# Raw first weights of the experts loaded through SyncE's hardware queue instead of GpSimd's software queue

**Trace summary.** One profiled execution on the slowest core, in us unless ns is written; L12 is line 12 of the kernel. 1 busy time (PEld: TensorE's weight loads), 2 busy tenths in 40 slices (PEclk: granted clock), 3 DMA queues, 4 the chain that ended last, 5 costly groups with the idle time before them and its releaser, 6 DMA issues.

```text
span 2033.2 us, 30857 instructions
## 1 busy us (share of the span) xinstructions
PE 1998.7 (98%) x11031; PEld 1832.0 (90%) x11031; DVE 1104.0 (54%) x1761; ACT 780.7 (38%) x1481; POOL 539.3 (27%) x732
## 2 busy tenths in 40 slices
PE   7999999999899999999999999999999999999999
PEld 5799999999778999889988899998899988899988
DVE  5842334346755565555655555655565654555553
ACT  5731223233513443334443334433344433444332
POOL 3300000001323333333333333333323333333330
PEclk9999999999899999999999999999999999999999
DMA  6610011123212222122531122221253211122211
GB/s 157 171 58 1 1 32 42 37 73 130 73 34 71 72 72 72 52 72 67 175 111 63 56 72 72 72 72 52 72 186 99 73 62 60 64 72 72 72 59 44
DMA packets 97007, 150.86 MB, mean 74 GB/s; under 512 B 32688, under 2 KB 52656, under 8 KB 96944
## 3 DMA queue, kind: packets, MB, share of 16 engines
q1 hardware_dynamic: 78000, 94.94, 15.1%
q0 software_dynamic: 18944, 55.07, 8.6%
HBM read 134.23 MB, written 15.73 MB: 74 GB/s over the span
## 4 chain that ended last, share of the span: by engine, by line
PE 93%; DVE 2%; ACT 2%; DMA 1%; issue 1%; POOL 1%; SPq 0%; DVEq 0%; ACTq 0%; POOLq 0%
PE ps L1580 12%; PE ps L1582 12%; PE ps L1578 12%; PE ps L1524 11%; PE ps L1526 11%; PE ps L1525 11%; PE ps L1403 6%; PE ps L1404 6%; PE ps L1405 6%; PE ps L1346 1%; DMA up_raw<-in_moe_w 1%; ACT acc L567 1%; PE ps L1325 1%; PE ps L1336 1%; DMA acc<-in_k 0%
## 5 line engine op out<-in xcount | busy, mean ns | idle before, releaser
L1582 PE MATMUL ps<-dn_hi,h_lo 128*128 128x512 f32 x1152 | 450.9, 391 | 0.0
L1580 PE MATMUL ps<-dn_lo,h_hi 128*128 128x512 f32 x1152 | 450.8, 391 | 0.0
L1578 PE MATMUL ps<-dn_hi,h_hi 128*128 128x512 f32 x1152 | 450.4, 391 | 0.2 <-DVE acc L1110 0.2
L509 POOL DMA_DIRECT2D up_raw<-in_moe_w x288 | 208.4, 728 | 696.0 <-DVE up_lo L1041 248.7
L1524 PE MATMUL ps<-X_hi,up_hi 128*128 128x384 f32 x768 | 258.7, 337 | 3.3 <-ACT sum_a L741 2.2
L1582 PEld LDWEIGHTS ps<-dn_hi,h_lo 128*128 128x128 f32 x1152 | 217.2, 189 | 45.5
L1526 PE MATMUL ps<-X_hi,up_lo 128*128 128x384 f32 x768 | 257.8, 336 | 0.0
L1525 PE MATMUL ps<-X_lo,up_hi 128*128 128x384 f32 x768 | 257.6, 335 | 0.0
L1578 PEld LDWEIGHTS ps<-dn_hi,h_hi 128*128 128x128 f32 x1152 | 217.3, 189 | 43.8 <-DVE acc L1110 0.6
L1580 PEld LDWEIGHTS ps<-dn_lo,h_hi 128*128 128x128 f32 x1152 | 217.2, 189 | 43.4
L1113 DVE SCALAR_TENSOR_TENSOR acc<-ps,P,acc 128x512 f32<-128x512 f32 x126 | 94.5, 750 | 278.9 <-PE ps L1582 278.9
(11 more groups left out here) (150 smaller groups left out, 3525.2 us busy)
## 6 DMA issues: line engine op xcount, KB each, us to landing
dn_raw<-in_moe_w SPq DMA_DIRECT2D x192, 256.0 KB, 2.6
up_raw<-in_moe_w POOLq DMA_DIRECT2D x96, 256.0 KB, 3.2
up_raw<-in_moe_w POOLq DMA_DIRECT2D x192, 128.0 KB, 2.9
xs<-X_hi SPq DMA_DIRECT2D x28, 192.0 KB, 2.5
xs<-X_lo SPq DMA_DIRECT2D x28, 192.0 KB, 2.5
acc<-in_v POOLq DMA_DIRECT2D x32, 144.0 KB, 3.5
X_hi<-xs SPq DMA_DIRECT2D x6, 768.0 KB, 4.3
X_lo<-xs SPq DMA_DIRECT2D x6, 768.0 KB, 5.8
```

The costliest lines, as they stand in the source:

```text
L509: pool.dma_start(up_raw[:, at * 256:at * 256 + width].rearrange("p (k f) -> p k f", f=128), w1_v[ds(e, 1), :, kt, f * 128:(f + 1) * 128].r ...
L1578: nc.tensor.matmul(dst, hh[:, f, cols], dn_hi[:, f, :], start=f == 0, stop=False, skip_group_check=True)
L1580: nc.tensor.matmul(dst, hh[:, f, cols], dn_lo[:, f, :], start=False, stop=False, skip_group_check=True)
L1582: last = nc.tensor.matmul(dst, hl[:, f, cols], dn_hi[:, f, :], start=False, stop=f == KF - 1, skip_group_check=True)
```

**Timings so far.**

| what | value |
|---|---|
| median of 3 runs | 2036.29 us (2036.02 to 2038.81) |
| the profiled execution's own time | 2034.91 us |
| its span | 2033.2 us |
| mean granted clock of TensorE | 0.993 |
| TensorE, VectorE, ScalarE, GpSimd busy | 98%, 54%, 38%, 27% |
| hardware queue q1 | 94.94 MB, 78000 packets |
| software queue q0 | 55.07 MB, 18944 packets |

**Computes.**

```python
def _moe2_ref(x, w_gate, w1, w2):          # x 2304 x 512, w1 8 x 512 x 1024, w2 8 x 1024 x 512
    N, D = x.shape
    E = w_gate.shape[1]
    logits = x @ w_gate
    logits = logits - logits.max()
    P = np.exp(logits)
    for _ in range(8):
        P /= P.sum(1, keepdims=True) + 1e-09
        P /= P.sum(0, keepdims=True) + 1e-09
        P *= N / E
    out = np.zeros((N, D), dtype=np.float32)
    for e in range(E):
        h = np.maximum(x @ w1[e], 0.0)
        ye = h @ w2[e]
        out += P[:, e:e + 1] * ye
    return out.astype(np.float32)
```

**Change tried.**

`load_up`, which issues the three DMAs of a quad, moves from GpSimd's program to SyncE's. Its waits and its transfers are the same. SyncE runs in order, so the calls now stand in one sequence with `load_dn`, `keep_pass`, `load_pair` and the output stores. GpSimd keeps only the mixing, in one loop.

```diff
--- before.py
+++ after.py
@@ -413,6 +413,16 @@
                                      xs[PAIR_ORDER[order], part, :, 4 * row * TOK:(4 * row + blocks) * TOK]
                                      ).then_inc(row_loaded[row], 16)
 
+            def load_up(e, i, n):
+
+                wait(sp, up_ready, LO_OPS[3] * i + (LO_OPS[n - 1] if n else 0))
+                for f, halves in ((n, ((1, slice(0, KD)),)), (n + QUADS, ((0, slice(2, 4)), (3, slice(0, 2))))):
+                    for at, kt in halves:
+                        width = (kt.stop - kt.start) * 128
+                        sp.dma_start(up_raw[:, at * 256:at * 256 + width].rearrange("p (k f) -> p k f", f=128),
+                                     w1_v[ds(e, 1), :, kt, f * 128:(f + 1) * 128].rearrange("e p k f -> p (e k) f")
+                                     ).then_inc(up_loaded, 16)
+
             load_q(0, 0, 0)
             for b in range(B):
                 load_step(0, b, b)
@@ -433,25 +443,48 @@
             for s in range(HALVES):
                 for j in range(0 if s else chunks, CHUNKS):
                     load_chunk(s, j, layer1_chunk(s, j))
+            sp.wait_ge(w_ready, CHUNKS * HALVES)
+            load_up(0, 0, 0)
             for n in range(2 * (PAIRS - 1)):
                 keep_pass(n)
+            load_up(0, 0, 1)
+            load_up(0, 0, 2)
             sp.wait_ge(hid_ready, LAST_UP)
             for n in range(2):
                 load_dn(0, 0, n)
+            load_up(0, 0, 3)
+
+            def loads(e, i, last=False):
+
+                for n in range(2, 6):
+                    load_dn(e, i, n)
+                if not last:
+                    load_up(e + 1, i + 1, 0)
+                for n in range(6, KF):
+                    load_dn(e, i, n)
+                if not last:
+                    for n in range(2):
+                        load_dn(e + 1, i + 1, n)
+                    for n in range(1, QUADS):
+                        load_up(e + 1, i + 1, n)
+
             for order in range(PAIRS):
                 i0 = E * order
                 with sp.Fori(0, E - 1) as e:
-                    for n in range(2, KF):
-                        load_dn(e, i0 + e, n)
-                    for n in range(2):
-                        load_dn(e + 1, i0 + e + 1, n)
+                    loads(e, i0 + e)
                 last = i0 + E - 1
-                for n in range(2, KF):
+                for n in range(2, 6):
+                    load_dn(E - 1, last, n)
+                if order + 1 < PAIRS:
+                    load_up(0, last + 1, 0)
+                for n in range(6, KF):
                     load_dn(E - 1, last, n)
                 if order + 1 < PAIRS:
                     load_pair(order + 1, last + 1)
                     for n in range(2):
                         load_dn(0, last + 1, n)
+                    for n in range(1, QUADS):
+                        load_up(0, last + 1, n)
                 for m in range(2 * SUB):
                     sp.wait_ge(out_done, 2 * SUB * last + m + 1)
                     sp.dma_start(out_v[2 * SUB * PAIR_ORDER[order] + m], y_out[:, m, :]).then_inc(stored, 16)
@@ -499,16 +532,6 @@
                     pair_heads(i)
                 if i >= LAG:
                     load_v(i - LAG)
-
-            def load_up(e, i, n):
-
-                wait(pool, up_ready, LO_OPS[3] * i + (LO_OPS[n - 1] if n else 0))
-                for f, halves in ((n, ((1, slice(0, KD)),)), (n + QUADS, ((0, slice(2, 4)), (3, slice(0, 2))))):
-                    for at, kt in halves:
-                        width = (kt.stop - kt.start) * 128
-                        pool.dma_start(up_raw[:, at * 256:at * 256 + width].rearrange("p (k f) -> p k f", f=128),
-                                       w1_v[ds(e, 1), :, kt, f * 128:(f + 1) * 128].rearrange("e p k f -> p (e k) f")
-                                       ).then_inc(up_loaded, 16)
 
             def mix_up(i, n):
 
@@ -533,23 +556,13 @@
                 pool.affine_select(out=ident2, in_=ident2, compare_op=ALU.not_equal, fill=1.0, base=0,
                                    pattern=[[-1, 128]], channel_multiplier=1).then_inc(gate_consts, 1)
 
-            pool.wait_ge(w_ready, CHUNKS * HALVES)
-            load_up(0, 0, 0)
             mix_up(0, 0)
             make_consts()
             for n in range(1, QUADS):
-                load_up(0, 0, n)
                 mix_up(0, n)
-            for order in range(PAIRS):
-                i0 = E * order
-                if order:
-                    for n in range(QUADS):
-                        load_up(0, i0, n)
-                        mix_up(i0, n)
-                with pool.Fori(1, E) as e:
-                    for n in range(QUADS):
-                        load_up(e, i0 + e, n)
-                        mix_up(i0 + e, n)
+            with pool.Fori(1, PAIRS * E) as i:
+                for n in range(QUADS):
+                    mix_up(i, n)
 
 
         @block.scalar
```

**Outcome.** The edit hardly moved the run time (+0.20%).

| | before | changed |
|---|---|---|
| median | 2035.9 us (19 runs, 2031.95 to 2038.81) | 2039.28 us (19 runs, 2036.77 to 2042.57) |
| ratio | | 1.002, 95% interval 1.0013 to 1.0027 |
| profiled execution's own time, span | 2034.91, 2033.2 us | 2040.13, 2038.3 us |
| GpSimd busy | 27% | 17% |
| hardware queue q1 | 94.94 MB, 78000 packets | 145.29 MB, 180912 packets |

The kernel became slower by 0.2%: 3.4 us between the medians, which is 0.17%, and 1.0020 by the recorded ratio. The two profiled executions differ by 5.1 us, more than the medians, so each stretch has to be looked at by itself.

What follows compares the result with a forecast made beforehand. TensorE bounds the repeating stage, ScalarE and VectorE only the hand-over into the first expert. 2036.3 us plus 2.5 (3.9 - 1.4) for the path plus 0.7 for the clock gives 2039.5 us, range 2035.0 to 2043.5.

Steps and rivals of the forecast that it cites:

- the two classes that had 0.58 and 0.36: Whole kernel: chance 0.58 of a time within 0.2% of before, 0.36 of slower by over 0.2%.
- the repeating stage is worth zero: Stage repeated for the 24 experts: TensorE always busy, GpSimd and SyncE changes off the path, so zero change.
- chunk 2 comes 3.9 us later: Hand-over into the first expert: chunk 2, behind up quad 3 on SyncE, lands at about 532.8, moving ScalarE by 3.9 us.
- the path grows by 2.5 us, and the clock adds 0.7: Hand-over into first expert: 3.9 us delay minus 1.4 us old wait gives 2.5; TensorE's lower clock adds an estimated 0.7.
- at the changes of token pairs no more than tenths: Changes of token pairs: TensorE does not wait there before, so no more than tenths of a us were expected.
- The strongest way to the other side: First expert: slack hides the late chunk, earlier up quads gain 1.4 us, a clock drop is spared: 2034 us.

**Why the prediction came out right, and where its terms were off.**

The forecast was 2039.5 us, slower by 0.16%, in a range of 2035.0 to 2043.5; measured were 2039.28 us and a ratio of 1.002 (1.0013 to 1.0027). The medians differ by 0.17%, but the recorded ratio stands on the bound of 0.2% between the two classes that had 0.58 and 0.36, so the choice between them is not borne out by it. The mechanism, a chunk made late by the new order, was right; that the number came out within 0.3 us owes something to luck, as the steps below show.

**The main cause.** SyncE issues its DMAs in the order of its program. In the changed kernel it waits, in the first expert's pass, for the last operation on up quad 2 (a quad is 512 KB of raw `w1`), issues the three DMAs of up quad 3 and only then `w2` chunk 2 (256 KB), which ScalarE needs first. ScalarE waits 5.41 us for that chunk (0.16 before), and TensorE then 3.93 us for ScalarE. In the first expert, from the copy of the router's logits to the last output group, TensorE's idle time grows from 10.37 to 12.98 us, and the granted clock was 0.86 where it was 0.89. With only chunks 2 and 3 issued ahead of the quad the kernel took 2032.89 us beside 2035.31 of the kernel before, a ratio of 0.9988 (0.9978 to 0.9998) for the changed kernel's 1.0020 (1.0013 to 1.0027): the whole loss is undone, and the queue is not to blame. The same late chunk in the kernel before, made by one added wait and no change of queue, gave a ratio of 1.0015 (1.0003 to 1.0028), the sign and not the size.

**The step "the repeating stage is worth zero".** Right: TensorE is busy 360.00 of 360.00 us in both kernels, at clock 1.00, while GpSimd's busy time falls from 122.43 to 72.04 us. With the first expert's quads back on GpSimd and the 23 later passes on the hardware queue the ratio was 0.9984 (0.9975 to 0.9993), so those passes cost nothing.

**The step "chunk 2 comes 3.9 us later".** The mechanism held, the size was 5.3 us: counted from the copy of the router's logits, ScalarE took the chunk at 4.15 us and now at 9.48, 1.4 us beyond the forecast. About 0.6 us of it is issuing: the forecast used 1.2 us from the first up issue to the chunk's, and it was 1.79 (531.79 to 533.58), 1.44 of them the three issues themselves, inside the estimate of 0.33 to 0.6 us each. The other 0.8 is the landing, put at the kernel's median of 2.6 us: issued at 533.58, the chunk was taken at 536.95, 3.4 us later, with 512 KB of the up quad just ahead of it on the same queue. Issued with the quad on the other queue it was taken after 2.6 us, and issued once the quad had landed after 2.8. The Trainium skill, "DMA: Bandwidth & Descriptors", section "Queues, rings and completion order", says that each DMA engine takes a queue's descriptors in ring order; by that rule the chunk comes behind the quad on each engine, and the trace agrees, with 3.4 us beside 2.6 and 2.8.

**The step "the path grows by 2.5 us, and the clock adds 0.7".** Up quad 3 reached ScalarE 12.10 us after the copy of the router's logits where it was 8.90: 3.2 us later for the forecast 2.5. The first expert as a whole grew by 4.24 us in the profiles, 2.61 of it idle time of TensorE and 1.63 more busy time at the lower clock, for three matmuls fewer (300 for 303). The forecast's total of 3.2 us was 1 us short in this pair of profiles, most of it in the clock's term. That the longer idle time is what lowered the clock is not shown: with 15.06 us of idle time, the most of all, the clock was 0.88, above the changed kernel's 0.86.

**The step "at the changes of token pairs no more than tenths".** This step missed, and so did its ground, that TensorE does not wait there before. The way from the first expert's last output to the second pair's first is 1.80 us shorter, 472.29 us for 474.09. In the kernel before, the raw quad 3 of the pass at the change of pairs, issued by GpSimd at 1039.05, kept VectorE on the quad's low half until 1046.1; the sum that TensorE needed came behind it, and TensorE started its next product late:

```profile
1044.63 1.54 DVE L1035 TENSOR_TENSOR X_lo<-up_raw,X_hi 128x768 fp32r<-128x768 f32 x1 [0.92 <-ACT X_hi L700]
1046.09 0.55 DVE L1062 TENSOR_TENSOR sum_b<-ps,sum_b 128x384 f32<-128x384 f32 x1
...
1046.69 0.44 PE L1524 MATMUL ps<-X_hi,up_hi 128*128 128x384 f32 x1 [0.59 <-DVE sum_b L1062]
```

It waited once more at 1049.26, for 0.20 us. Start for start, its matmuls lose 1.4 us at these two places and the other 0.4 at 614.4 us, early in the second expert. In the changed kernel TensorE waits for neither ScalarE nor VectorE anywhere beyond 640 us. VectorE began the same low half 439.45 us after the first expert's last output for 440.75 in the kernel before.

All four kernels with the hardware queue in the later passes take 472.3 us here; the two with the software queue take 474.09 and 472.91, and the second of them loses another 1.6 us at the next change of pairs, waiting 0.84 us there for the same sum. So the new queue does earn something, 1.6 to 2.3 us over both changes, and in the changed kernel the late chunk hides it. The net came out near the forecast because two misses have opposite signs: 1.0 us too little for the first expert, 1.8 us of gain not foreseen. Together they leave 2.4 us in the profiles; the other 1.0 of the 3.4 between the medians is not assigned to any place, and one profile for each kernel can't do it.

**The strongest way to the other side.** It supposed that slack would hide the late chunk, with 2034 us. There was no such slack: with ScalarE waiting 0.16, 3.15, 5.41 and 7.08 us for the chunk TensorE's idle time was 10.37, 11.76, 12.98 and 15.06 us. Its other half, that an earlier quad would pay, is not shown. With the two chunks put ahead of it, up quad 3 reaches ScalarE 0.73 us earlier than before, counted from the copy of the router's logits, and the median is 2032.89 us; but with the first expert's quads back on GpSimd, and so no earlier, it is 2032.42. What both kernels share is the hardware queue in the later passes.

**What stays open.** With chunk 2 held until up quad 3 had landed, TensorE idled 2.1 us more than in the changed kernel and the time did not grow: ratio 1.0017 (1.0008 to 1.0026). In its profile the busy time was 2.0 us less at clock 0.88 instead of 0.86. That the clock evens out a longer wait in the mean is possible; one profile for each kernel doesn't show it.

**What to carry to other kernels.**

Moving a load to another engine's queue moves it into that engine's order. Look at every place where the moved load waits for something, and at what stands behind it and is needed sooner: there the wait is handed on, here 0.2% from one pair of chunks in one pass of 24. Where no matmul waited, cheaper issues earned nothing in this kernel; their worth showed at the changes of token pairs, and in the time of the whole it was hidden by an ordering fault of the same change. So look for waits of the limiting engine at each hand-over of the kernel before, and not in the repeating stage alone.

**What the runs showed of the hardware.**

- The 50 MB that changed queue went from about 2.98 KB a packet to 0.49 KB: q0 lost 16896 packets and 50.35 MB, q1 gained 102912 and 50.35 MB. Six times the packets for the same bytes cost no time that could be seen (with chunks 2 and 3 put first the ratio was 0.9988): the queues' share of the engines went from 15.1% + 8.6% to 23.7% + 0.8%, and the landing of a 256 KB up load from 3.2 to 2.7 us, of a 128 KB one from 2.9 to 2.7. The Trainium skill, "DMA: Bandwidth & Descriptors", section "Specifications", puts the first byte at about 1 us for the software path and 0.6 us for the hardware path; the trace agrees in direction, with 0.5 and 0.2 us less.
- One issue of such a DMA takes 373 ns on SyncE (median, L422) and took 714 ns on GpSimd (L509).
- For nearly the same matmuls of the first expert (300 and 303 of them in the stretch), TensorE was busy between 66.05 us at a mean granted clock of 0.93 and 70.38 us at 0.86, in six profiles of six kernels. The spread of 4.3 us is larger than the difference between the medians of the two kernels.
